# Attention and two routed MoE layers on one core: order of DVE's copies, of the routing steps, of two loads and of TensorE's fill matmuls

**Profiler page.** The page is one execution under the profiler, slowest core; times in us unless marked ns, Lnnn a source line. Parts: engine busy times, 40 slices in busy tenths (PEclk is TensorE's granted clock), DMA queues, the critical chain, the costliest instruction groups (busy, mean ns, idle before and its releaser), DMA issues.

```text
span 653.6 us, 12256 instructions
## 1 busy us (share of the span) xinstructions
PE 604.8 (93%) x3604; PEld 351.5 (54%) x3605; DVE 314.8 (48%) x666; ACT 266.9 (41%) x439; POOL 185.6 (28%) x166
## 2 busy tenths in 40 slices
PE   7749999999999999988999998999788999899985
PEld 6628777777777777766333333333284333333321
DVE  5325666666665757554355555556573120222210
ACT  4524556565565656510533333331102433343310
POOL 4281734445262640001111221222101122222222
PEclk9888999999999999997999999999778999999998
DMA  4786354353626261005999489544309788741111
GB/s 108 165 293 144 96 106 118 83 137 61 141 60 159 53 227 69 21 18 191 417 382 399 154 326 367 189 176 165 142 23 316 286 300 315 274 172 41 42 49 42
DMA packets 42635, 111.58 MB, mean 171 GB/s; under 512 B 16020, under 2 KB 16020, under 8 KB 41536
## 3 DMA queue, kind: packets, MB, share of 16 engines
q1 hardware_dynamic: 38528, 99.03, 47.3%
q0 software_dynamic: 4080, 12.22, 5.4%
HBM read 102.68 MB, written 12.06 MB: 176 GB/s over the span
## 4 chain that ended last, share of the span: by engine, by line
PE 77%; DMA 11%; DVE 4%; issue 3%; POOL 2%; SPq 1%; ACT 1%; DVEq 0%; POOLq 0%
PE psum L904 34%; PE psum L688 13%; PE psum L702 10%; PE psum L736 8%; DMA w2ring<-in_moe_w_dram 5%; PE psum L891 3%; DMA xraw<-moe_in,rows_in 3%; PE psum L764 2%; DMA qraw<-in_q_dram 2%; PE psum L822 1%; PE psum L748 1%; PE psum L732 1%; POOL KT L332 1%; ACT probs L988 1%; PE psum L906 1%
## 5 line engine op out<-in xcount | busy, mean ns | idle before, releaser
L904 PE MATMUL psum<-w2ring,HT 128*64 x304 | 138.7, 610 | 12.2 <-DVE orow L1293 5.9
L906 PE MATMUL psum<-wright,HT 128*64 128x512 f32 x304 | 138.8, 611 | 0.0
L904 PE MATMUL psum<-w1ring,XT 128*64 x304 | 134.5, 595 | 2.0 <-ACT XT L1095 1.8
L906 PE MATMUL psum<-wright,XT 128*64 128x512 f32 x304 | 134.5, 595 | 0.0
L1150 DVE TENSOR_SCALAR_CACHE_REDUCE probs<-psum 128x1152 f32<-128x1152 f32 x72 | 97.5, 1357 | 75.0 <-PE psum L688 75.0
L317 DVE COPY wright<-w2ring 128x1024 f32 x76 | 48.7, 693 | 165.2 <-PE psum L906 125.7
L688 PE MATMUL psum<-KT,QT 128*128 128x384 f32 x480 | 105.2, 358 | 12.9 <-POOL QT L338 9.6
L988 ACT ACTIVATE probs<-probs,nmax 128x1152 f32<-128x1152 f32 x72 | 90.7, 1260 | 47.0 <-DVE probs L1150 47.0
L688 PEld LDWEIGHTS psum<-KT,QT 128*128 128x128 f32 x480 | 83.3, 195 | 25.0 <-POOL QT L338 10.1
L904 PEld LDWEIGHTS psum<-w2ring,HT 128*64 128x64 f32 x304 | 41.1, 140 | 94.6 <-issue 94.6
L702 PE MATMUL psum<-ident,probs 128*128 128x128 f32 x648 | 82.2, 275 | 3.3 <-ACT probs L988 2.9
(11 more groups left out here) (165 smaller groups left out, 614.9 us busy)
## 6 DMA issues: line engine op xcount, KB each, us to landing
w1ring<-in_moe_w_dram SPq DMA_DIRECT2D x64, 512.0 KB, 8.5
w2ring<-in_moe_w_dram SPq DMA_DIRECT2D x64, 512.0 KB
qraw<-in_q_dram SPq DMA_DIRECT2D x30, 288.0 KB, 7.5
kraw<-in_k_dram SPq DMA_DIRECT2D x14, 576.0 KB, 7.0
V<-in_v_dram SPq DMA_DIRECT2D x8, 576.0 KB, 3.8
moe_in<-zero SPq DMA_DIRECT2D x9, 256.0 KB, 3.0
wnext<-in_next_w_dram SPq DMA_DIRECT2D x1, 2304.0 KB, 16.6
out_dram<-moe_in SPq DMA_DIRECT2D x1, 2304.0 KB, 9.6
```

The source lines that it names most:

```text
L904: pe.matmul(psum[0:GRAIN, b, :], lhs[:, c * P:c * P + GRAIN], left, start=first, stop=last, skip_group_check=True)
L906: return pe.matmul(psum[GRAIN:P, b, :], lhs[:, c * P + GRAIN:(c + 1) * P], wright[k][:, cols], start=first, stop=last, skip_group_check=True)
```

**Old kernel.**

- median of 3 runs: 652.67 us (651.04 to 656.55)
- profiled execution: 655.43 us, span 653.6 us
- mean granted clock of TensorE: 0.964
- TensorE matmul busy: 604.8 us (93%)
- VectorE, ScalarE, GpSimd busy: 314.8 (48%), 266.9 (41%), 185.6 (28%) us
- HBM: 102.68 MB read, 12.06 MB written

**Reference program.**

```python
q_pool = q.reshape(B, H, S // 2, 2, D).mean(axis=3)
attn = softmax(scale * q_pool @ k.T)            # row sum + 1e-9
x = (attn @ v) as (1152, 512)

# layer 1: each token goes to its best expert, with a capacity
e = argmax(x @ w_gate); g = softmax(x @ w_gate)[e]
out[i] = g * (relu(x @ w1[e]) @ w2[e])          # 0 where the expert is full

# layer 2: tokens with x @ w_skip > 0 only, the others pass through
out[i] = x[i] + g * (relu(x @ w1[e]) @ w2[e])
```

**Patch.** Five things. In a step of the tile loop DVE copies y first and then fills the right copy of the next W2 (the expert's number is read ahead of the wait). In the routing the gate's sum and reciprocal come ahead of the wait for the counts, and the gate products come behind the row list. SyncE issues the first layer's first W2 load before it waits for the first gather, and the copy of the second layer's input to the output before it waits for the second routing and gather. TensorE's fill matmuls are spread: 8, 15, 12 in a layer's routing become 8 (6 in the second layer), 17, 5 and 9, with a short bfloat16 matmul after every third of the row-list matmuls, and two fills before and after the turning of the last tile of the first layer.

```diff
-        def fill_right(eng, copy, k, m, t, filled, free=None):
+        def right_slot(eng, k, m, t):
             place = t * PER_TILE + 1
...
             expert = eng.value_load(tab_grain[m][0:1, at], min_val=0, max_val=E - 1)
-            slot = eng.snap(ring_slot(k, m, expert))
-            if free is not None:
-                eng.wait_ge(*free)
+            return expert, eng.snap(ring_slot(k, m, expert))
+
+        def fill_right(eng, copy, k, m, expert, slot, filled):
             for part in range(PARTS):
                 eng.wait_ge(w_loaded[k][part], expert * 16 + (E * m + 1) * 16)
@@ sync
             sp.wait_ge(zeroed, NT * 16)
+            sp.wait_ge(x_stored, 16 * 4 * H)
+            load_matrix(SECOND, 0, 0)
             sp.wait_ge(x_loaded_[0], 16)
-            load_matrix(SECOND, 0, 0)
             load_matrix(SECOND, 0, 1)
...
             rest = sp.value_load(tab_n[0][0:1, 0:1], min_val=0, max_val=NSLOT - 2)
+            sp.wait_ge(y_stored_[0], rest * 16 + 32)
+            sp.dma_start(out, x_dram[1]).then_inc(out_filled, 16)
             sp.wait_ge(tables_ready, 2)
             sp.wait_ge(x_loaded_[1], 16)
-            sp.wait_ge(y_stored_[0], rest * 16 + 32)
-            sp.dma_start(out, x_dram[1]).then_inc(out_filled, 16)
             load_second(1, 2, 0, 7)
@@ tensor
+            def keep_briefly(at):
+                pe.matmul(bank(at, P), whole[:], before[:], start=True, stop=True, skip_group_check=True)
...
-                keep_busy(8, HID_BANK + 1)
+                keep_busy((8, 6)[m], HID_BANK + 1)
                 pe.wait_ge(hot_ready, m + 1)
...
                 mm.then_inc(pos_ready, 1)
-                keep_busy(15, HID_BANK + 1)
+                keep_busy(17, HID_BANK + 1)
...
+                    if t % PLACED == PLACED - 1:
+                        keep_briefly(HID_BANK + 1)
                 mm.then_inc(rows_found, 1)
+                keep_busy(5, HID_BANK + 1)
                 pe.wait_ge(gates_cut, m + 1)
...
                 mm.then_inc(gates_found, 1)
-                keep_busy(12, HID_BANK + 1)
+                keep_busy(9, HID_BANK + 1)
...
                 y_product(rest + 1)
                 if m == 0:
+                    keep_busy(2, HID_BANK + 1)
                     turn_y(rest + 1)
+                    keep_busy(2, HID_BANK + 1)
                     next_logits()
@@ vector
+                dve.wait_ge(exp_ready, m + 1)
+                reduce(of(r_sum), of(r_exp), ALU.add)
+                link(nc.vector.tensor_scalar(of(r_sum), of(r_sum), EPS, None, ALU.add))
+                link(nc.vector.reciprocal(of(gate), of(r_sum)))
+
                 dve.wait_ge(pos_ready, m + 1)
...
-                dve.wait_ge(exp_ready, m + 1)
-                reduce(of(r_sum), of(r_exp), ALU.add)
-                link(nc.vector.tensor_scalar(of(r_sum), of(r_sum), EPS, None, ALU.add))
-                link(nc.vector.reciprocal(of(gate), of(r_sum)))
+                link(nc.vector.memset(rows_in[m][:, NSLOT:NSLOT + 2], 0.0))
                 link(nc.vector.tensor_copy(r_gcut[:, 0, 0:n], of(gate)))
                 tt(r_gcut[:, 1, 0:n], of(gate), r_gcut[:, 0, 0:n].bitcast(F32), ALU.subtract)
+                dve.wait_ge(rows_found, m + 1)
+                found = psum[:, 7, 0:NSLOT]
+                nc.vector.tensor_scalar(rows_in[m][:, 0:NSLOT], found, -1.0, 0.0, ALU.add, ALU.max).then_inc(rows_in_ready, 1)
                 for i in range(2):
                     last = nc.vector.tensor_tensor(r_ids[:, 1 + i, 0:n, :], of(r_tile), ...
                 last.then_inc(gates_cut, 1)
-                (memset of rows_in, wait for rows_found, rows_in as above)
...
                 def step(t):
-                    fill_right(dve, nc.vector.tensor_copy, SECOND, m, t + 1, w2_right_[m], (y_done_[m], t + (START + 1)))
+                    following = right_slot(dve, SECOND, m, t + 1)
                     copy_y(m, t)
+                    fill_right(dve, nc.vector.tensor_copy, SECOND, m, *following, w2_right_[m])
```

More of the change, by code:

```diff
@@ L1116, in step @@
                     if not isinstance(t, int):
-                        fill_right(act, nc.scalar.copy, FIRST, m, t + 1, w1_right_[m])
+                        fill_right(act, nc.scalar.copy, FIRST, m, *right_slot(act, FIRST, m, t + 1), w1_right_[m])
                     copy_hidden(t)
@@ L1383, in _ @@
                 last.then_inc(gates_cut, 1)
[L1385 to L1388, removed]
                 tt(r_sq[:], bc(r_nt[:].unsqueeze(1), [P, E, E]), upto[:], ALU.mult)
@@ L1402, in _ @@
                 dve.wait_ge(x_stored, 16 * 4 * H)
-                fill_right(dve, nc.vector.tensor_copy, FIRST, m, 0, w1_right_[m])
+                fill_right(dve, nc.vector.tensor_copy, FIRST, m, *right_slot(dve, FIRST, m, 0), w1_right_[m])
                 if m == 0:
@@ L1423, in step @@
                         next_logits(t)
-                fill_right(dve, nc.vector.tensor_copy, FIRST, m, 1, w1_right_[m], (hidden_done_[m], START + 1))
-                fill_right(dve, nc.vector.tensor_copy, SECOND, m, 0, w2_right_[m])
+                following = right_slot(dve, FIRST, m, 1)
+                own = right_slot(dve, SECOND, m, 0)
+                dve.wait_ge(hidden_done_[m], START + 1)
+                fill_right(dve, nc.vector.tensor_copy, FIRST, m, *following, w1_right_[m])
+                fill_right(dve, nc.vector.tensor_copy, SECOND, m, *own, w2_right_[m])
                 step(0)
```

**Forecast.** From 286 us on, TensorE's own stream was taken to bound the kernel. Savings of 8.5 + 4.4 + 5.7 + 1 = 19.6 us, less 2.5 given back, made 17 us: 635.5 us, range 628.5 to 643.

**After the run.** Run time went down by 2.9%.

| | before | after |
|---|---|---|
| median of 4 runs | 653.96 us (651.04 to 656.55) | 635.22 us (634.66 to 635.75) |
| ratio, 95% interval | | 0.9714 [0.9668, 0.9761] |
| profiled execution, span | 655.43, 653.6 us | 635.2, 633.4 us |
| mean granted clock | 0.964 | 0.983 |

The account below looks back on a forecast made before the run.

Parts of the forecast that it names:

- The gaps before the W2 products: Four TensorE waits for DVE's y copy, 11.1 us together, would lose 8.5 us with y copied first.
- The clock would hold over a short gap at the loop ends: Before each layer's last W2 product, a gap of only 1.3 us would keep the full clock: 4.4 us more.
- The heads' own fills hold the first tile back: In both routings, nine full-clock fills and a row list 0.8 us sooner save 2.4 and 3.3 us.
- Less crowded gathers, about 1 us: Moving the output copy to a stretch where DMA idles makes layer two's first gathers less crowded: about 1 us.
- The 2.5 us given back for a clock that dips after all: Allowance taken off the 19.6 us sum in case TensorE's clock still dips, leaving 17 us.
- The way to slower: W2 load and output copy crowd both layers' first gathers, first hidden products run cold: +23 us against 14 gained, 661 us.

**Why the prediction was right.**

The prediction was 635.5 us; the change took 635.22. The number and the main cause were right; two smaller steps were not, as told below, and part of the closeness is luck. The main cause of the gain is that DVE copies y out of PSUM before it fills the right copy of the next W2: with this order alone the kernel took 641.66 us against 654.07, and with everything but this order 647.89, 12.7 us over the full change. The rest (fills, gates behind the row list, two loads moved) is worth 6.4 to 7.0 us. It acts at the layers' heads, from the start of a routing to the first hidden product.

**The gaps before the W2 products: right.** The step was that TensorE stood 11.1 us for a y that DVE had ready to copy, of which 8.5 would go, and with them 4.4 us of low clock behind the gaps at the loops' ends, 12.9 us in all. Measured for the order alone: 12.4. In its trace no wait for the y copy was left, and the loops were 9.3 us shorter. Inside the loops DVE waited for parts of the next W2 while it held y; at the loops' ends it waited for nothing, and the gap of 3.2 us was its own fill of 2.5 us and the y copy of 0.7. The clock's part is shown by itself: with fill matmuls put into the end gaps, and nothing else, the product ran at the full clock though it still came as late, and the kernel took 650.34 us against 654.07, 3.7 us for the 4.4 predicted. The last product of layer one took 9.3 us before and 6.5 without the low clock. The Trainium skill, TensorE: Matmul & The Clock Gate, section "HAM oscillation — how this bites in real kernels", says that a wait in front of a tile's matmuls can leave them cold, and reckons the penalty as the throttled time times (1 - 1.2/2.4). Here some 5.4 us ran with pairs 0.85 us apart; by that section's reckoning an estimate of the loss is 2.7 us, and 2.8 were measured.

**The clock would hold over a short gap at the loop ends: right.** The step was that with only 1.3 us of gap left there the full clock would stay. They were 0.9 and 1.7 us in the kernel after, and both last products took 6.5 us.

**The heads' own fills hold the first tile back: right in sum, wrong in how it is had.** The step was that TensorE's own slow fills hold the first tile back, and that nine fills at the full clock and a row list 0.8 us sooner give 2.4 us in layer one and 3.3 in layer two. The traces show 2.5 and 5.2. The 3.3 is no more than the shortening of the fills (5.5 to 2.2 us), and the sooner list is not in it. In layer two the list came 1.6 us sooner (10.98 us from the routing's start before, 9.42 after), and the way from the list to the first tile was 3.7 us shorter.

What failed is the price of the fills by themselves: before they were run alone, 4.5 us were expected of them. They brought nothing alone (656.06 against 654.07, ratio 0.9988 to 1.0058), and 1.3 us on top of y first; with the row list ahead of the gate products too the time went from 640.33 to 636.75, 3.6 us more (ratios to the kernel before of 0.9785 [0.975, 0.9819] and 0.9727 [0.9671, 0.9784], which just overlap). With the old y order it was the same way round: 656.06 us with the fills, 647.89 with the row list and the loads moved too. The new place of the row list was never run alone, so its share is argued from these differences.

The fills did shorten the heads in the trace of the run with them alone, by 1.6 and 4.2 us, but the loops behind gave it back. TensorE was free before the gathered rows were there and idled 1.9 us, and the first hidden product ran at a granted clock of 0.81 over 9 us, where it had been 1.00 before: the low clock moved from fills to a product on the path, 1.7 us of loss (8.2 us and not 6.5). In the second loop it waited 2.9 us for the second gather, 1.5 more than before, and a W2 product behind a wait for y ran in part at the low clock as well, 1.7 us more. This is shown for its profiled execution, its fastest; why the median lay 5 us higher still, at mean clocks of 0.957 to 0.974, no trace here shows.

**Less crowded gathers, about 1 us: size about right, mechanism wrong.** The step was that with the output copy out of the way the first gathers of layer two get faster. With the loads' order put back the kernel took 1.5 us more (636.75), but the second gather of layer two took 8.4 us in the kernel after, as before (8.4), and 8.1 with the old order. The early W2 load can be seen to help a little at most: the kernel with y first and fills but the late load waited 0.6 us for that load; the kernel after did not, and neither did the kernel with the loads' order put back. Where the 1.5 us come from stays open. In the trace of the kernel with the loads' order put back the clock fell to 0.74 in the second head, which took 20.0 us and not 15.6; chance in the clock may be all of it.

**The 2.5 us given back for a clock that dips after all: not needed here.** The full sum was 19.6 us, and with 2.5 given back 17 were forecast from a median of 652.67. Against the median of 653.96 with one run more, the gain is 18.7. So the forecast of the gain was 1.7 us short, and the 0.3 us between forecast and time are luck in part. In the trace of the kernel after, the clock held at both heads and both loops' ends. It did dip at a head in three of the four other traces with the new fills.

**The way to slower: half of it was seen, in other kernels.** The danger named was that loads crowd the first gathers (8.4 us and not 3.8), and that TensorE, idle meanwhile, runs each first hidden product at the low clock, 23 us in all. In the kernel after, the first gathered rows were turned within 3.9 us of the gather's issue in either layer, and the clock held. The cold first hidden product did come in three other traces, in layer one alone, behind gathers whose rows were turned within 3.8 to 4.0 us, and cost 1.7 us each time.

**What to carry to other kernels.**

When the engine that the kernel waits for holds a finished result while it waits for a load or makes a copy that is needed later, its queue order is the fault, not its speed: let it hand over what is ready before it waits for what is not. Price a gap in front of a dense matmul stretch twice, for the gap and for the clock behind it, and test the second by filling the gap without closing it. Fill matmuls are a bridge to a known event: here fewer of them gave nothing by themselves, as the idle time came back in front of real work, so look first for what makes that event sooner.

**What the runs showed of the hardware.**

The clock behind a short idle spell is not set by the length of the spell alone. TensorE's programs in the kernel after and in the one with the loads' order put back are the same, yet in the profiled executions the nine last fills of routing two took 2.25 us in the one and 4.19 in the other. In three of five traces with the new fills the granted clock was 0.81 over the 9 us from the start of layer one's first hidden product, behind idle spells of 1.9, 2.0 and 1.05 us, while behind 1.03 and 1.06 us in the two others it was 1.00. One wait for y in the middle of the second loop lasted 2.61, 2.62, 2.43 and 2.52 us in four traces with the old y order; the W2 product behind it took 6.5 us in the first two and 8.2 in the others (granted clock 1.00 and 0.81 over 9 us). The Trainium skill, TensorE: Matmul & The Clock Gate, section "What's actually happening", says that the number of cold matmuls at the start of one and the same kernel varies from run to run; the two unlike traces of one program show such a variation in the middle of a kernel.

The y order also decided how much the runs scatter: the kernels with y first spread over 1.1 to 2.5 us (4 runs each), those with the old order over 4.6 to 9.1 us (10 runs each), the kernel before over 8.5 us (19 runs), and over 5.5 in its first 4. In the ten runs with the fills alone the mean clock went from 0.957 at 660.24 us to 0.977 at 651.13. The wait in the middle of the second loop is one place where the clock differs from trace to trace, by 1.7 us. That such gaps in front of the W2 products make up the whole scatter is likely by this, but was not traced.

A wait can be named after the wrong event. In three traces with the old y order the gap at the end of the first loop, 3.2 us or what fills had left of it, is put down to a W2 load; TensorE began about 0.7 us behind the end of DVE's y copy in each, as in the kernel before, where it is put down to that copy.
